# First layer's two products by seven block products instead of eight, recombined in PSUM

### Which function is being tuned?

```python
# x: (2304, 512), w_a and w_b: (512, 1536), w_out: (1536, 512)
a = x @ w_a
b = x @ w_b
x = a * b @ w_out
# w_in: (512, 2048), w_out: (2048, 512)
h = x @ w_in
P = a[0] + a[1] * h + a[2] * h**2 + a[3] * h**3
Q = 1.0 + abs(b[0]) * abs(h) + abs(b[1]) * h**2
out = (P / (Q + 1e-06)) @ w_out
```

### Which lines change?

Feature blocks 0 and 1 keep the old form. For the other ten blocks, `(w_a, w_b)` of one feature block is taken as a 2 x 2 block matrix (a or b, by lower or upper half of the 512 inputs), and two token tiles by the same input halves as another. Their product is formed with Strassen's seven block products where the old code has eight. Each block product is 6 matmuls (2 chunks, 3 passes), in `seven`. One feature block of one pair of tiles is called a quad; there are 30 quads, and two of them (two feature blocks, same pair) are a block of the loop. The weight sums S1 to S4 are new work of POOL (`sums`, four subtractions or additions of 128x256), the input sums T1 to T4 are made once for a pair of tiles, by POOL for pair 0 and by DVE for pairs 1 and 2. The seven products go to three PSUM banks, A, B and F: ACT copies A into B within PSUM (`seed`), copies F and B out at two points (`copy_p7`, `copy_u2`), and DVE adds and multiplies (`corners`). The products with `w_out` follow one loop block later, in two stretches of 24 matmuls (`second_sum`). The loop over tiles is now outside the loop over features, so first-layer weights are loaded and prepared three times, in slices of 128 columns. TensorE's and DVE's new core:

```diff
+            def quad_head(n):
+                A, B, F = n % 2, 2, 3
+                pe.wait_ge(ws_ready, 3 * (n + 1))
...
+                    pe.wait_ge(prod1_done, n - 1)
+                seven(n, A, A11, x_at(n, 0, 0)).then_inc(p1_done, 1)
...
+                    pe.wait_ge(c21_done, n)
+                seven(n, F, S3, x_at(n, 0, 1)).then_inc(p7_done, 1)
+                pe.wait_ge(seeded, n + 1)
+                seven(n, B, S2, t_at(n, T2), onto=True).then_inc(p6_done, 1)
+
+            def quad_tail(n):
+                A, B, F = n % 2, 2, 3
+                seven(n, A, A12, x_at(n, 1, 0), onto=True)
+                pe.wait_ge(u2_copied, n + 1)
+                seven(n, B, S1, t_at(n, T1), onto=True).then_inc(p5_done, 1)
+                pe.wait_ge(p7_copied, n + 1)
+                seven(n, F, A22, t_at(n, T4), onto=True).then_inc(p4_done, 1)
+                pe.wait_ge(c22_done, n + 1)
+                seven(n, B, S4, x_at(n, 1, 1), onto=True).then_inc(p3_done, 1)
...
+            for blk in range(BLOCKS):
+                quad_head(2 * blk)
+                if blk == 0:
+                    second1(PLAIN + 1)
+                else:
+                    second_sum(blk - 1, 0)
+                quad_tail(2 * blk)
+                if blk > 0:
+                    second_sum(blk - 1, 1)
+                quad_head(2 * blk + 1)
+                quad_tail(2 * blk + 1)
```

```diff
+            def seed(n):
+                act.wait_ge(p1_done, n + 1)
...
+                nc.scalar.copy(ps[:, 2, 0:TILE], ps[:, n % 2, 0:TILE]).then_inc(seeded, 1)
...
+            def corners(n):
+                c22, c21 = corner[:, 2 * (n % 2), :], corner[:, 2 * (n % 2) + 1, :]
+                dve.wait_ge(p5_done, n + 1)
+                dve.wait_ge(p7_copied, n + 1)
+                nc.vector.tensor_tensor(c22, ps[:, 2, 0:TILE], c22, ALU.add).then_inc(c22_done, 1)
...
+            for blk in range(BLOCKS):
+                n = 2 * blk
...
+                corners(n)
+                rest_g(n, 0)
+                if blk > 0:
+                    add_sums(blk - 1, 1)
+                rest_g(n, 1)
+                pair, part = blk // BPP + 1, blk % BPP
+                if pair < PAIRS:
+                    if part == 1:
+                        make_t1(pair)
+                    if part == 2:
+                        make_t2(pair)
+                    if part == 3:
+                        make_t4(pair)
+                        rest_t(pair, T1)
+                        rest_t(pair, T2)
+                    if part == 4:
+                        rest_t(pair, T3)
+                        rest_t(pair, T4)
...
+                corners(n + 1)
+                rest_g(n + 1, 0)
+                rest_g(n + 1, 1)
```

POOL's work and SP's loads in the loop (`sums(n)` waits for the loads of `w_a` and `w_b`; for n = 1 also for the last old-form product, `out_done`; `rest_ws` are three subtractions, `rest_wo` one):

```diff
+            for blk in range(BLOCKS):
+                sums(2 * blk + 1)
+                rest_ws(2 * blk + 1)
+                if blk < BLOCKS - 1:
+                    rest_ws(2 * blk + 2)
+                if blk > 0:
+                    rest_wo(2 * blk)
+                rest_wo(2 * blk + 1)
+                if 2 * blk + 4 < QUADS:
+                    sums(2 * blk + 4)
...
+            for blk in range(BLOCKS):
+                if blk > 0:
+                    sp.wait_ge(p3_done, 2 * blk)
+                    load_ab(2 * blk + 1)
+                    sp.wait_ge(sum_done1, DC * 2 * blk)
...
+                load_wo(2 * blk + 1)
+                if 2 * blk + 4 < QUADS:
+                    sp.wait_ge(ws_ready, 3 * (2 * blk + 3))
+                    load_ab(2 * blk + 4)
```

More of the change, by code:

```diff
@@ L54, in attention_moe_moe2 @@
     PLAIN = MERGED * G1
-    OUT1 = STEPS1 - PLAIN
+    OUT1 = G1
+    PAIRS = TILES // 2
+    BPP = GROUPS1 - 1
+    BLOCKS = PAIRS * BPP
+    QUADS = 2 * BLOCKS
+    QPP = 2 * BPP
+    HALF = 2 * P
+    A11, A12, S3, A22, S1, S2, S4, WO = (i * HALF for i in range(8))
+    SLOT = WO + D
+    W_EVEN, W_ODD, T_EVEN, T_ODD = range(4)
+    HI, LO = 0, 1
     LAG2 = 3
@@ L122, in before @@
             return turn + (slot - back) // RING, (slot - back) % RING
[L125 to L137, removed]
+        kT, qT, prob, attn = (tmp[:, i * D:(i + 1) * D] for i in range(4))
+        attnT = tmp[:, 4 * D:6 * D].rearrange("p (r h n) -> p r h n", r=HP, h=2)
         def grouped(x):
@@ new lines, in first_w, with w_slot, in_stage, raw_w @@
+        def first_w(half, start, n):
+            if start < SLOT:
+                assert start + n <= SLOT
+                return w[:, T_ODD, half, start:start + n]
+            return w[:, W_ODD, half, S4 + start - SLOT:S4 + start - SLOT + n]
+        FIRST_CUTS = (0, PW, 2 * PW, 3 * PW, 4 * PW, SLOT, PPG1 * PW)
+        def w_slot(n):
+            return (W_EVEN, W_ODD)[n % 2]
+        def in_stage(n):
+            return n % 2 == 0 and n > 0
+        def raw_w(n, start, stop):
+            if in_stage(n):
+                return stage[:, start:stop]
+            return w32[:, w_slot(n), LO, start:stop]
@@ L187, in attention_moe_moe2, with order_of_sums @@
-        SPLIT12 = {kk: kk - 1 for kk in range(1, 1 + PPG2)}
-        SPLIT2 = {4 + i: (i,) for i in range(PPG2)}
+        X2_AT = {2 * BPP: 0, 2 * BPP + 1: 1, 2 * BPP + 2: 2, 2 * BPP + 3: 3}
+        def order_of_sums(n):
+            return {0: 0, 1: 2, 2: 1}.get(n, n - 1 if n % 2 == 0 else n + 1 if n + 1 < QUADS else n)
         def hidden(step):
@@ L253, in _ @@
[L253 to L264, removed]
+            sp.wait_ge(av_done, UNITS)
@@ new lines, in rest_t @@
+            def rest_t(pair, i):
+                raw, hi, lo = t_parts(pair, i)
+                pool.wait_ge(t_hi_done, T_OPS * pair + T_ORDER.index(i) + 1)
+                nc.gpsimd.tensor_tensor(lo, raw, hi, ALU.subtract).then_inc(t_ready, 1)
+            for i in range(PPG1):
+                rest_first(i)
+            make_t1(0)
+            make_t2(0)
+            make_t4(0)
+            sums(0)
+            for i in T_ORDER:
+                rest_t(0, i)
+            rest_ws(0)
+            rest_wo(0)
@@ new lines, in _ @@
+            sums(2)
+            for blk in range(BLOCKS):
[8 more added lines that the diff above has]
+                    sums(2 * blk + 4)
+                if blk > 2 * BPP:
+                    rest_w2(0, blk - 2 * BPP - 1)
+            for i in range(PPF2):
+                rest_w2(1, i)
@@ L431, in second1, with seven @@
                                                 start=f == 0 and n == 0, stop=f == G1 - 1 and n == 2)
                 last.then_inc(out_done, 1)
+            def seven(n, bank, at, right, onto=False):
+                i = 0
+                for kb in range(2):
+                    (lh, ll), (rh, rl) = w_pair(w_slot(n), at + kb * P), right(kb)
+                    for left, moving in ((lh, rh), (lh, rl), (ll, rh)):
+                        last = nc.tensor.matmul(ps[:, bank, 0:TILE], left, moving, start=i == 0 and not onto, stop=i == 5,
+                                                skip_group_check=onto)
+                        i += 1
+                return last
@@ L661, in _ @@
+            for i in range(PPF2 - 1):
+                round_w2(1, i)
+            round_g(QUADS - 1, 0)
+            round_g(QUADS - 1, 1)
             act.wait_ge(coef_loaded, 32)
```

599 lines of the change are left out of this document (422 added, 177 removed).

### What did one profiled run look like?

How to read it: one execution, slowest core, us unless ns; L and a number is a source line. 1 busy time by engine, 2 the same in 40 slices (tenths; PEclk the granted TensorE clock), 3 DMA queues, 4 the chain that set the end, 5 groups by cost and what they waited for, 6 DMA issues and landing times.

```text
span 936.0 us, 13617 instructions
## 1 busy us (share of the span) xinstructions
PE 928.3 (99%) x5776; PEld 880.4 (94%) x5776; DVE 577.2 (62%) x792; ACT 438.7 (47%) x654; POOL 93.6 (10%) x77
## 2 busy tenths in 40 slices
PE   8999999999999999999999999999999999999998
PEld 8899989999999999999999999999999999999996
DVE  3655552233333322333344499997999899999987
ACT  4655554121211221122123468786676666665663
POOL 2100003110111111011022001110111001100000
PEclk9999999999999999999999999999999999999999
DMA  9744312010000010001011000110010001000102
GB/s 215 159 101 102 80 46 69 23 34 12 23 23 23 12 34 24 12 24 35 1 46 34 12 1 23 35 34 1 23 34 23 12 12 35 23 1 12 57 35 101
DMA packets 72061, 37.58 MB, mean 40 GB/s; under 512 B 57920, under 2 KB 64064, under 8 KB 72000
## 3 DMA queue, kind: packets, MB, share of 16 engines
q1 hardware_dynamic: 72000, 36.71, 15.3%
HBM read 31.98 MB, written 4.72 MB: 39 GB/s over the span
## 4 chain that ended last, share of the span: by engine, by line
PE 98%; DVE 1%; ACT 0%; POOL 0%; issue 0%; DVEq 0%; POOLq 0%
PE ps L387 56%; PE ps L512 21%; PE ps L430 14%; PE ps L306 3%; PE ps L330 2%; PE ps L348 2%; PE ps L302 1%; DVE y L823 0%; ACT tmp L574 0%; DVE tmp L833 0%; DVE tmp L852 0%; DVE tmp L846 0%; POOL tmp L274 0%; DVE tmp L839 0%; DVE tmp L843 0%
## 5 line engine op out<-in xcount | busy, mean ns | idle before, releaser
L387 PE MATMUL ps<-x_hi,w_hi 128*128 128x384 f32 x960 | 322.4, 336 | 0.1
L387 PE MATMUL ps<-x_hi,w_lo 128*128 128x384 f32 x960 | 321.4, 335 | 0.0
L387 PE MATMUL ps<-x_lo,w_hi 128*128 128x384 f32 x960 | 321.1, 334 | 0.0
L387 PEld LDWEIGHTS ps<-x_hi,w_hi 128*128 128x128 f32 x960 | 180.2, 188 | 2.9 <-DVE tmp L852 0.4
L387 PEld LDWEIGHTS ps<-x_lo,w_hi 128*128 128x128 f32 x960 | 180.2, 188 | 1.7
L387 PEld LDWEIGHTS ps<-x_hi,w_lo 128*128 128x128 f32 x960 | 180.2, 188 | 0.0
L758 DVE TENSOR_TENSOR tmp<-ps,tmp 128x384 f32<-128x384 f32 x72 | 40.2, 558 | 219.6 <-ACT tmp L635 210.5
L284 POOL TENSOR_TENSOR w_lo<-w_raw,w_hi 128x512 fp32r<-128x512 f32 x62 | 84.4, 1362 | 709.1 <-ACT w_hi L599 709.1
L635 ACT COPY tmp<-ps 128x384 f32<-128x384 f32 x62 | 29.9, 482 | 257.0 <-PE ps L387 257.0
L512 PE MATMUL ps<-w_lo,g_hi 128*128 128x512 f32 x288 | 112.9, 392 | 0.0
L512 PE MATMUL ps<-w_hi,g_lo 128*128 128x512 f32 x288 | 112.1, 392 | 0.0
(11 more groups left out here) (67 smaller groups left out, 1199.1 us busy)
## 6 DMA issues: line engine op xcount, KB each, us to landing
w_raw<-in_moe_w_out SPq DMA_DIRECT2D x26, 256.0 KB, 2.7
out<-y SPq DMA_DIRECT2D x18, 256.0 KB, 2.0
y<-in_q SPq DMA_DIRECT2D x16, 256.0 KB, 4.3
y<-in_k SPq DMA_DIRECT2D x16, 256.0 KB, 4.4
y<-in_v SPq DMA_DIRECT2D x16, 256.0 KB, 3.2
w_raw<-in_moe_w_in SPq DMA_DIRECT2D x16, 256.0 KB, 3.0
w_raw<-in_moe_w_a SPq DMA_DIRECT2D x10, 256.0 KB, 2.7
w_raw<-in_moe_w_b SPq DMA_DIRECT2D x10, 256.0 KB, 2.7
```

The lines of the kernel that those rows point to most:

```text
L387: last = nc.tensor.matmul(dst, left, right, start=n == 0, stop=n == 3 * len(pairs) - 1)
```

### How fast was the old version?

| what | value |
|---|---|
| median of 3 runs | 938.41 us (937.95 to 938.48) |
| the profiled execution's own time | 937.76 us |
| its span (first to last instruction) | 936.0 us |
| TensorE busy | 928.3 us, 99% of the span |
| VectorE (DVE) busy | 577.2 us, 62% |
| ScalarE (ACT) busy | 438.7 us, 47% |
| GpSimd (POOL) busy | 93.6 us, 10% |
| stretches: attention with the first feature group | 0 to 144 us |
| rest of the first layer | 144 to 545 us, roughly |
| second layer | to 936 us |

### What did the forecast say?

PE, busy in all 389.00 us of the rewritten stretch, was taken as the bound. 937.8 - 31.2 (matmuls) + 14.2 (T sums) + 3.8 (first odd quad) + 3.0 (attention) = 927.6 us, range 911 to 938.

### Did it help?

The edit saved 1.1% of the run time.

The changed kernel takes a median of **927.87 us** (927.56 to 927.91) beside 938.18 us (937.93 to 938.48) for the kernel before, four runs each: a ratio of 0.9888, with an interval of 0.9874 to 0.9902. The profiled execution took 927.83 us. The forecast was 927.6 us.

The account below looks back on a forecast made before the run.

Parts of the forecast that it names:

- What is removed: Rewritten stretch: 180 matmuls go at a measured 0.1733 us each, 31.2 us less.
- The short hand-overs: Between block products: seed, copy of B and c22 return within one product, margins 0.13 and 0.05 us; cost 0.
- rival B: Block products: hand-overs miss, TensorE waits 75 times; with 0.15 us lateness 947 us, slower than before; chance 0.10.
- a restart itself costs 0.11 us: TensorE after a wait: second matmul comes 0.28 us after the first instead of 0.17.
- What POOL does to DVE: Loop blocks, pairs 1 and 2: DVE's T sums take turns with POOL, c22 late in parts 1 to 3; 14.2 us more.
- Rival A: Loop blocks: the T sums cost nothing, DVE keeps its turn or POOL is elsewhere; 913.4 us; chance 0.22.
- The first odd quad: Before quad 1: TensorE waits for POOL's sums and subtractions, 3.8 us more, between 3.3 and 5.
- D: First odd quad's gap: clock falls to 1.2 GHz, losing 1.9 us, 929.5 us; counted within the forecast's 0.60.
- The attention stage: Pair 0's T sums on POOL make DVE wait once or twice in three or four units; 3 us more (0 to 6).
- Between the layers: first2 waits 0.3 us for quad 29's last product, an earlier 0.26 us wait goes; zero in all.
- Rival C: Loop: POOL becomes the bound, a block takes 24 us with late loads; about 937 us; chance 0.08.

Follow-up runs that it names:

- e7: Changed kernel with the first block product of each quad made twice, 180 matmuls more; 950.41 us, ratio 1.0129 to the kernel before.
- e9: Changed kernel with POOL's subtractions in the six loop blocks with T sums before the c22 add replaced by memsets, run for its profile; 918.16 us.
- e2: Changed kernel with the T sums of parts 1 to 3 moved behind the odd quad's corners and rest_g; 918.10 us.
- e3: Changed kernel with 30 transposes of the identity into an unused bank on TensorE ahead of the first odd quad; 926.11 us.
- e5: Changed kernel with POOL's wait for the last old-form product moved from the first odd quad's first sum to its fourth; 923.50 us.
- e4: Changed kernel with ACT's rounding of the second layer's fourth weight piece (second slice) at step 1 instead of step 3; 924.60 us.
- e6: Changed kernel with an extra ACT copy of bank A to unused SBUF before each seed, making seeds late; 933.47 us.

### Why was the prediction right, and where it was not?

| step | forecast, us | measured, us | by |
|---|---|---|---|
| 180 matmuls fewer | -31.2 | -31.2 | chain, e7 |
| T sums taking turns with POOL | +14.2 | +11.3 | block periods, e9, e2 |
| first odd quad | +3.8 | +5.5 | 3.9 wait with its restart, 1.6 clock; e3, e5 |
| attention stage | +3.0 | +0.7 | timeline |
| between the layers | 0 | +3.0 | waits; e4 |
| start of the kernel | not named | +0.7 | see below |
| sum | -10.2 | -10.0 | spans -9.9 |

The 3.0 are 0.25 for quad 29 and 0.28 behind it (12.76 for 72 matmuls, where 72 x 0.1733 is 12.48), the wait of 2.6 and 0.26 behind it (4.38 for 4.12), less 0.4 that the wait of the earlier trace rows had cost. The forecast's sum is against its 937.8, -10.2. Of the measured one 0.1 us is left over. The 1.56 us of clock in the T term belong to this profile: by the same reckoning (from the piece behind the first 60 matmuls to the one behind the last wait) the term was 9.8 in e3 and 10.4 in e5, which had none, and 13.4 in e4, where the clock fell twice.

**What is removed** was right to the tenth: 180 x 0.1733. The Trainium skill's formula ("TensorE: Matmul & The Clock Gate", Back-to-back issue gap), by which the forecast worked out 0.1625 us, is there that of an isolated matmul; the blocks of e7, 0.1733 each, decide for the measured distance.

**The short hand-overs** were right: no seed, no copy and no c22 add is late unless DVE is held, and rival B did not come. The ACT copy within PSUM took 463 ns on average and the one to SBUF 479 (the groups of L926 and L936 between 156 and 512 us), a little faster, as the Trainium skill has it ("PSUM — Partial Sum Buffer", Specifications). In e6, where it stands right behind another copy, it took 487 beside 482, so the advantage isn't there in every place. But in rival B the step "a restart itself costs 0.11 us" failed: e6 measured 0.19 us lost for 0.23 late. With B's own case of 0.15 us late, 75 restarts would have cost 75 x 0.10 = 7.5 us, and B would have been 935, not 947 and not slower than before. The rows I read had it: in the earlier trace rows the second matmul comes 0.11 us later than in the stream, but the first starts 0.01 us after its weight load (545.82, 545.83), where in the stream it comes about one matmul, 0.17 us, after it. 0.11 less 0.16 is -0.05. The forecast counted only the first of the two.

**What POOL does to DVE** was the right mechanism with the right six places: parts 1 to 3 of either pair, and nothing in part 4. The size was 2.9 us too large. Parts 1 and 2 cost 1.25 each, not 1.85: the T sums began 17.4 us into the block, not 17.8, and from the end of the first to the add, in which each engine had two turns, it took 3.9 us and not 4.3, so DVE reached the add at 22.2, not 23.0. Part 3 was 2.7 us late in pair 1, not 3.6, but there the clock added 1.56. Three experiments bear on the cause: without POOL's reads the term is gone whole (e9), with the T sums behind the add it is nearly gone (e2), and with 1.04 us more of matmuls ahead of the add it shrinks (e7). Rival A, the T sums at no cost, did not come; most of what it would have brought is what e2 gets. The Trainium skill's rule ("SBUF — State Buffer", Who interferes with whom) agrees with what this case shows of it: operations with two SBUF inputs are held beside POOL's reads, those with one input from PSUM (L1128, 553 ns on average between 156 and 512 us) are not, nor was the T sum under POOL's plain write in e9.

**The first odd quad**: the wait was 3.65 us for 3.8. With its restart it cost 3.9. What failed is that D, the fallen clock, stood as a rival within the forecast and not in the sum: its 1.9 us (1.6 in this profile, up to 2.7 in others) had no place there, because no row before showed the lower clock. e3 shows it by itself. Nor did I ask the same of the T waits, where part 3 of pair 1 paid 1.56.

**The attention stage**: forecast 3.0, found 0.7. One of the 18 units was held for long. Timeline of the changed kernel, DVE:

```profile
74.82 1.31 DVE L1080 TENSOR_SCALAR ssum<-ssum 128x8 f32<-128x8 f32 x1
76.40 2.14 DVE L1086 TENSOR_TENSOR tmp<-tmp,sinv 128x512 f32<-128x512 f32 x1
```

Both stood behind POOL, 1.1 and 1.5 us longer than without it (the same operations of the kernel before took 0.17 and 0.69), and the unit was 0.6 us longer. The first has a single input, of 8 columns: such a small operation is held as well. The range that I gave, 0 to 6, held it; the value taken was too high: it was one unit and not two, and delays of 2.6 us in it cost 0.6, so it had 2.0 us to spare and not 1.3.

**"Between the layers", "Zero"**, is the step that failed outright. It looked at the products and the last c22 and not at the weights: the fourth piece of the second weight slice is rounded by ACT (L870) only when `second2` is about to need it, and POOL's L434 takes 1.54 us more. In the kernel before TensorE had no wait for it; there was only the one of the earlier trace rows, for DVE. The hand-over of quad 29, put at 0.3 us, cost 0.53 with its restart. With e4 the wait for L434 is gone. The rule that the forecast follows elsewhere, to ask what is late next at every wait that goes, was not applied here.

**The start** of the first 24 matmuls lay between 31.03 and 32.65 us in the profiles of these kernels, whatever the edit; the 0.7 is taken for such scatter, and its cause was not looked for.

**Rival C** was refuted: POOL is 75.5% busy as forecast, and TensorE waits for it once in the loop.

So the total was right because 2.9 and 2.3 us too much (T sums, attention) met 1.7 and 3.0 too little (first odd quad with its clock, between the layers) and 0.7 of start. That they cancel is luck. What deserved trust was the size of each large term and its place; the last microsecond did not.

### What carries over to other kernels?

When a change moves work to DVE and POOL, list where POOL runs, and put DVE's two-input SBUF work behind whatever TensorE waits for, not ahead of it: the same instructions in another order were worth 10 us here. Count an idle stretch of TensorE of a few microseconds at more than its length, since the clock may fall behind it. And trace every buffer that the next stage needs, not only those that the diff names: the one wait that I put at zero was in a stage whose code had hardly changed.

### What did the runs show of the hardware that I had not expected?

- **The clock after a wait of TensorE is not settled by the wait's length.** After the 2.6 us wait between the layers, with the same operations of ACT and POOL ahead of it, 18 matmuls took 4.38 us in the changed kernel (clock 1.00 from 545 to 556) and 6.00 in e9 (0.83 from 535 to 545). The same place took 4.4 in e2, e5 and e7 and 6.0 in e3 and e6. After the first gap, some 3.7 us, it fell in every profile that has it (the changed kernel, e2, e4, e6, e7, e9), and without the extra work of e6 and e7 60 matmuls took 12.26 to 13.37 us where 10.69 is full speed: 1.6 to 2.7 us. Among the waits for the c22 add, those of 2.37 us were followed by 24 matmuls in 5.99 us in the changed kernel and in 6.02 and 5.91 in e4, but in 4.43 in e3 and in 4.46 and 4.45 in e5, where 4.43 is full speed; one of 2.17 us in e6 by 6.19, and those of 1.84 in the changed kernel and in e3 by 4.43. What decides for waits of this length stays open.
- **A small operation can stand as long as a large one.** DVE's 128x8 addition L1080 took 1.31 us behind POOL, and 0.17 in the kernel before.
- **A late weight load costs its own lateness, less about 0.05 us**, and nothing for the restart (e6, and 203.16 in the changed kernel).
